# Idle products on TensorE between the gate logits and the second mixture's first tile

## The edit

It adds a function that issues n products of 512 columns, each of 128 x 128 weights taken from the weights in W, into the first bank of H2, which no one reads before the first tile overwrites it. It is called at four places: 18 before the wait for the picks, 14 after the rank products, 14 after the index products, 6 after the first tile's transposes. The wait for the constants moves ahead of the first call, beside a new wait for the first expert's split weights.

```diff
@@ -1462,8 +1462,16 @@
             last.then_inc(lg_psum, 1)
 
 
+            def keep_busy(n):
+
+                for i in range(n):
+                    at = W[:, i % 8 * BANK:(i % 8 + 1) * BANK]
+                    pe.matmul(H2[:, 0:BANK], at[:, 0:P], at, start=True, stop=True)
+
+            pe.wait_ge(consts_ready, 9)
+            pe.wait_ge(w_ready, SLICES + CPE + CPP)
+            keep_busy(18)
             pe.wait_ge(picks_ready, 1)
-            pe.wait_ge(consts_ready, 9)
             wide = (NT + 1) * E
 
@@ -1473,6 +1481,7 @@
             last.then_inc(ranks_ready, 1)
+            keep_busy(14)
 
             for c in range(TOPK):
                 pe.wait_ge(rows_ready, c + 1)
@@ -1551,6 +1561,7 @@
 
             pe.wait_ge(routed, 1)
             x_transposes(0)
+            keep_busy(6)
             step(0, first=True)
```

## What the kernel has to compute

```python
def reference(...):
    x = _attn_ref(q, k, v, proj)            # 16 heads, 768 x 64 each; mask by 6 hash bits
    x = x.transpose(0, 2, 1, 3).reshape(1536, 512)
    h = x @ w_in                             # 512 -> 2048
    x = (h / (1 + exp(-1.702 * h))) @ w_out  # 2048 -> 512
    logits = x @ w_gate + log1p(exp(x @ w_noise)) * noise      # 1536 x 8
    top2 = the two largest logits of each token; top2_w = softmax of the two
    for e in range(8):
        h = maximum(x[mask] @ w1[e], 0)      # 512 -> 1024, tokens that chose e
        out[mask] += top2_w * (h @ w2[e])    # 1024 -> 512
    return out
```

## Baseline

| what | value |
|---|---|
| time, median of 3 runs | 964.31 us (962.35 to 965.63) |
| profiled execution: its own time / its span | 966.51 us / 964.7 us |
| TensorE busy in the span | 903.7 us (94%) |
| mean granted TensorE clock | 0.98 of full speed |
| TensorE waits after 576 us, in total | 2.0 us for VectorE, 0.8 us without a releaser shown |

### Profiler output for the unedited kernel

The page is one execution under the profiler, slowest core; times in us unless marked ns, Lnnn a source line. Parts: engine busy times, 40 slices in busy tenths (PEclk is TensorE's granted clock), DMA queues, the critical chain, the costliest instruction groups (busy, mean ns, idle before and its releaser), DMA issues.

```text
span 964.7 us, 14482 instructions
## 1 busy us (share of the span) xinstructions
PE 903.7 (94%) x4928; PEld 772.9 (80%) x4928; DVE 416.0 (43%) x687; ACT 345.5 (36%) x639; POOL 520.4 (54%) x259
## 2 busy tenths in 40 slices
PE   3999999999999999999999459999999999999995
PEld 2999989999888877777777448888888888888884
DVE  3899999999622232223222646222222222222221
ACT  2788888888522222122212302222222222222220
POOL 1667766665392000000049069896939398894654
PEclk9999999999999999999999759999999999999999
DMA  8556476554470010001040512653232235241693
GB/s 224 160 143 173 126 204 164 127 133 121 174 295 1 1 44 0 1 1 44 1 175 0 218 54 67 209 207 123 96 110 109 100 120 196 81 149 45 164 240 55
DMA packets 47624, 112.24 MB, mean 116 GB/s; under 512 B 6325, under 2 KB 6409, under 8 KB 47562
## 3 DMA queue, kind: packets, MB, share of 16 engines
q1 hardware_dynamic: 35338, 85.66, 29.1%
q0 software_dynamic: 6176, 14.43, 6.3%
q10 hardware_dynamic: 6048, 11.27, 3.1%
HBM read 68.69 MB, written 24.42 MB: 97 GB/s over the span
## 4 chain that ended last, share of the span: by engine, by line
PE 87%; DVE 7%; ACT 2%; issue 1%; DMA 1%; SPq 1%; POOLq 0%; ACTq 0%; DVEq 0%
PE PT L1275 6%; PE O L1289 6%; PE H L1516 6%; PE H L1517 6%; PE H L1518 6%; PE Y L1537 6%; PE Y L1539 6%; PE Y L1538 6%; PE HP L1366 5%; PE HP L1368 5%; PE HP L1367 5%; PE YP L1386 4%; PE YP L1387 4%; PE YP L1388 4%; PE SP L1264 3%; PE SP L1265 3%
## 5 line engine op out<-in xcount | busy, mean ns | idle before, releaser
L577 POOL TENSOR_TENSOR W<-RAW,NIL 128x2048 fp32r<-128x2048 f32 (+1 forms) x44 | 144.8, 3292 | 246.0 <-DMA RAW<-in_w_dram 245.9
L630 POOL TENSOR_TENSOR W<-RAW,W 128x2048 fp32r<-128x2048 f32 (+1 forms) x44 | 184.8, 4199 | 3.5
L1000 DVE TENSOR_TENSOR HP<-HP,SG 128x512 f32<-128x512 f32 x48 | 33.6, 699 | 166.7 <-ACT SG L806 166.7
L1516 PE MATMUL H<-W,TXH 128*128 x248 | 100.5, 405 | 2.5 <-DVE TXL L1188 1.8
L1537 PE MATMUL Y<-W,THH 128*128 x248 | 99.4, 401 | 2.0 <-DVE THL L1194 2.0
L915 DVE TENSOR_TENSOR PLO<-PT,PHI 128x512 fp32r<-128x512 f32 x144 | 98.0, 685 | 7.4 <-ACT PHI L764 5.0
L873 ACT ACTIVATE THH<-TH 128x512 fp32r<-128x512 f32 x62 | 33.7, 597 | 181.0 <-DVE STG L1199 162.6
L1518 PE MATMUL H<-W,TXL 128*128 x248 | 97.7, 394 | 0.0
L1517 PE MATMUL H<-W,TXH 128*128 x248 | 97.6, 394 | 0.0
L1539 PE MATMUL Y<-W,THL 128*128 x248 | 96.9, 391 | 0.0
L1538 PE MATMUL Y<-W,THH 128*128 x248 | 96.4, 389 | 0.0
(11 more groups left out here) (218 smaller groups left out, 1879.5 us busy)
## 6 DMA issues: line engine op xcount, KB each, us to landing
RAW<-in_w_dram SPq DMA_DIRECT2D x32, 1024.0 KB, 9.7
result_slots<-ZERO SPq DMA_DIRECT2D x1, 7936.0 KB
result_slots<-STG ACTq DMA_DIRECT2D x31, 256.0 KB, 2.4
RAW<-in_w_in_dram SPq DMA_DIRECT2D x4, 1024.0 KB, 7.8
RAW<-in_w_out_dram SPq DMA_DIRECT2D x4, 1024.0 KB, 5.8
QF<-in_qt_dram SPq DMA_DIRECT2D x8, 384.0 KB, 5.3
KF<-in_kt_dram SPq DMA_DIRECT2D x8, 384.0 KB, 3.2
VF<-in_vt_dram SPq DMA_DIRECT2D x8, 384.0 KB, 5.2
```

Of the source, the lines that this page charges most:

```text
L577: pool.tensor_tensor(out, src, nil.to_broadcast(shape), ALU.add).then_inc(done, 1)
L630: pool.tensor_tensor(W[:, bass.ds(part + WPART + off, size)], RAW[slot * 2 + which][:, bass.ds(off, size)], W[:, bass.ds(part + off, size) ...
L1516: pe.matmul(hp, TXH[:, d, :], wh, start=(d == 0), stop=False)
```

## Forecast, written ahead of the run

TensorE, where the change acts, waits on VectorE's routing chain, then the first gather; from 575 us it is the limit nearly everywhere. Gains 2.6, 0.66 and 0.3 sum to 3.6 us, less 0.6: 3.0, so 961.3 us, between 959.5 and 963.3.

## Timing with the edit

Change in run time: -0.29%.

| what | before | after |
|---|---|---|
| time, median | 964.27 us (20 runs, 962.35 to 966.28) | 962.18 us (20 runs, 959.65 to 963.91) |
| profiled execution: its own time / its span | 966.51 / 964.7 us | 961.10 / 959.3 us |
| TensorE busy in the span | 903.7 us (94%) | 917.2 us (96%) |

The medians are 2.09 us apart. The ratio of the two sets of runs is 0.9971, with a 95% interval of 0.9963 to 0.998, which is 1.9 to 3.6 us. The two profiled executions are 5.4 us apart, which is more than that: the one of before, at 966.51 us, was slower than all 20 timed ones.

A forecast was written before the change was run, and what follows sets the result against it.

The forecast's parts named there:

- The tile's term: First tile, 569.07 to 574.8 us: some 13 products start 0.43 us apart instead of 0.23, a gain of 2.6 us.
- The transposes' term: Four transposes ahead of the first tile's split: 1.10 us at half clock, 0.44 at full, a gain of 0.66 us.
- The rank and index products' term: Rank and index products, ahead of the first tile: a gain of perhaps 0.3 us.
- The allowance: 0.6 us taken from the 3.6 us sum for runs whose clock rises late or falls again between the bursts.
- The first two bursts: At half clock 18 products take 7.7 us in an 8.4 us pause, 14 take 6.0 in 6.8: off the path.
- That the gain reaches the end: From 575 us on TensorE is the limit nearly everywhere, so what it gains earlier should reach the end.
- The way to the other side: Clock still half at 566 us: transposes 0.9 us later, split passed by 0.7, first tile as slow; about 966 us.

## Looking back

### Why the prediction was right

**The main cause.** The first tile of the second mixture now starts at the full clock. Before, its first products stood 0.43 us apart until the granted clock rose 5.7 us into the tile; after, they stand 0.23 apart from the start, and the tile's 24 products take 5.71 us instead of 8.42. Of the four bursts of added products, the last two alone, 14 in the pause for the first gather and 6 after the first tile's transposes, gave the whole gain (ratio 0.9969, against 0.9971 for all four). The 18 before the picks and 14 after the rank products, without the last two bursts, left the first tile at half clock for 5.2 us and are not shown to have gained anything (0.9989, interval 0.9977 to 1.0002). All 52 products at 16 columns instead of 512 gave none (0.9999).

**The time.** Forecast were 961.3 us, 3.0 less than before; measured were 962.18 us, 2.1 less by the medians and 1.9 to 3.6 by the interval of the ratio. The largest of the stated chances, 0.52, was on a gain of over 0.3%; the ratio puts it at 0.29% and the medians at 0.22%, on the other side of that bound, which had 0.43. By the terms of the sum, 2.6 for the tile, 0.66 for the transposes and 0.3 for the rank and index products less an allowance of 0.6 make 3.0 us; the two profiled executions have 2.71, 0.64, nothing, and 0.52 lost, 2.83 us.

**The tile's term.** Reckoned as 13 products times 0.20 us, 2.6 us; the traces of before and after give 2.71. It is not a constant: in the four kernels whose first tile began at half clock (before, two variants of the bursts, and one with VectorE operations moved) the full clock came 5.7, 5.2, 4.5 and 3.6 us later, so the term is 1.7 to 2.7 us. The trace that the prediction rested on was the dearest of the four, so that the term agreed so closely with this pair of traces is in part luck, and for a typical execution it may be too large. The Trainium skill, "TensorE: Matmul & The Clock Gate", Part 1, says that the moment of the change differs between runs of one kernel, since it depends on where the first product falls. The four traces differ in the same way, but they are of four kernels, one execution each, so that one kernel's runs differ so is not shown by them.

**The transposes' term.** Forecast 0.66 us for the four transposes at full clock instead of half; the stretch from the first transposes to the first product went from 2.86 to 2.22 us, 0.64 less. The 6 products behind the transposes ended at 566.99 us, before VectorE's part of the split at 567.02, so they stayed off the path as forecast.

**The rank and index products' term.** Forecast 0.3 us, and in the profiled execution it did not come: the rank products took 0.83 us before and after, the second index products 0.80 both times, since the clock had fallen again at 547.5 and at 557.7 in what was left of the pauses. Only the first index products met a full clock (0.51 us instead of 0.80), and they are not on the chain that ended last. Where the rank products did meet a full clock, in the kernel without the last two bursts, they took 0.57.

**The allowance.** The prediction took 0.6 us off for runs in which the clock rises late or falls again between the bursts; both happened. In the profiled execution it rose for good at 564.5, when 12 of the 14 products in the pause for the gather had begun at half clock. They took 5.71 us in the chain where the wait for the gather had been 5.19, and the transposes came 0.52 us later relative to the index products. With only the last two bursts the clock rose earlier in the same 14 products, they took 4.82 us and TensorE still waited 0.60 for the gather.

**The first two bursts,** forecast to stay off the path, did: TensorE still waited 2.57 us for the picks behind the 18 products and 0.95 us for the first one-hot tables behind the 14.

**That the gain reaches the end.** It does: from the second tile on TensorE is the limit, and in the profiled execution nothing was given back. That trace even shows 0.99 us more gained later, because TensorE had no idle time at the third tile, and this was not foreseen. It is no accident of one execution: of six kernels with VectorE's operations in their place, the three with a half-clock first tile idle there for 0.77 to 1.35 us and the three with a full-clock one not at all. Whether it counts in the timed runs is open: with six of these operations moved away, in the kernel without idle products, the trace lost the idle time and the timed ratio was still 1.0008 (0.9996 to 1.0021). The forecast did not need it.

**The way to the other side,** idle products still at half clock when the tile arrives, and a first tile as slow as before, showed in none of the four traces of kernels that had the last two bursts. Only its first step came in part: the transposes were pushed back by 0.52 us, where it had 0.9.

### What to carry to other kernels

Find where TensorE comes back from a pause to dense work, compare the spacing of its first products with the spacing later, and count how many are slow: that is most of what there is to win, here 1.7 to 2.7 us of 964, and the small work just ahead of them adds a little (0.64 for the transposes). Put the idle work directly before the dense work, since here what earlier pauses had brought was lost in the next one, and make it wide products: those of 16 columns looked busy and raised nothing here, though whether by their width or by the shorter burst is not separated. Size it by its time at half clock against the wait it fills (14 x 0.43 = 6.0 against 5.19 us, which cost 0.52 us where the clock rose late), and judge a change of this size by the stage in the traces and by many timed runs, not by the spans of two profiled executions, which here differed by 5.4 us where the timed runs give 1.9 to 3.6.

### What was not expected of the hardware

TensorE was shown busy all the time while the clock fell: before the change in the row of 540.50 to 541.00 us, among the 32 logits products of 16 columns, busy 0.50 of 0.50 us and a mean clock of 0.65. In the changed kernel it fell in the same half microsecond (mean 0.61) when TensorE was 1.1 us into the added 512-column products, with no pause since the logits products.

The clock fell at very different places of the same code: 0.6 us before the end of the logits products in the kernel before, 2.1 us after it in the kernel with only the last two bursts, although TensorE's program is the same in both up to there. The changed kernel had it fall 0.9 us after the end of the logits, and the same kernel with 10 products instead of 14 in the pause for the gather 1.8 us before it; their programs are the same up to there as well.

Small VectorE operations on 128 x 12 and 128 x 31 elements, 0.17 to 0.24 us by themselves, took up to 4.5 us when GpSimd was working on 128 x 2048 elements, and ended within 0.05 us of it. The Trainium skill, "SBUF — State Buffer", Who interferes with whom, says that VectorE's copies, casts and scalar operations can need ports that GpSimd holds for a whole instruction. The held ones here were scalar operations and casts, which agrees; one thing does not fit so simply: in the kernel before, the held cast had begun at 588.70, 0.5 us ahead of that GpSimd operation (589.18), while GpSimd was still at the gather's instruction. The two held operations together took 6.6 to 8.6 us in the six traces with all these operations in place, but no run here shows that the whole kernel's time depends on it.
